# Feed-forward weights read raw for every block and split in place, with part of the inverse's fetch issued by ScalarE

### What does this kernel compute?

```python
# attention, for every t
y[:, :, t] = np.einsum('bhd,bhde->bhe', rt, state)
Sa = np.einsum('bhde,bhe->bhd', state, at)
state = state * wt[:, :, None, :] - np.einsum('bhd,bhe->bhde', Sa, bt) + np.einsum('bhd,bhe->bhde', vt, kt)
# feed-forward layer ("first"), x is 3072 x 320
r = np.maximum(x @ w_in, 0.0)
x = (r * r) @ w_out
# experts
p = domain_probs / (domain_probs.sum(-1, keepdims=True) + 1e-09)
for e in range(E):
    out += p[:, e:e + 1] * (np.maximum(x @ w1[e], 0.0) @ w2[e])
```

### What was edited?

The two scratch tensors, RAW1 and RAW2 and all stores of split weights are gone. Every unit of every block is read raw from `wb` into the low half of its own buffer (U1R and U2R are float32 views of the memory of U1B and U2B). ScalarE then writes the high half and VectorE subtracts in place. ScalarE issues the loads behind the squares, SyncE the first two units. `fill` puts the split of unit g+1's up weights, and of unit g's down weights, behind a `down`. The down weights are laid out with columns 256 to 319 first. Of `bring`, the four transfers of the inverse with h = 0 are issued by ScalarE, at its own place in the sequence and behind its own waits for the saved inverse.

```diff
@@ fill @@
-                    g = at // 2
-                    if at % 2 == 0 and 1 <= g < UNITS - 1:
-                        split_up(g + 1)
-                    if at % 2 == 0 and 2 <= g < UNITS:
-                        split_down(g)
-                    if at % 2 == 1 and 1 <= g < UNITS - 1:
-                        keep_up(g + 1)
-                    if at % 2 == 1 and 2 <= g < UNITS:
-                        keep_down(g)
                 else:
                     down((n - 3) // 2 if n < N_PIECES - 2 else n - N_PIECES // 2)
+                    g, f = divmod((n + 1) // 2, 2)
+                    if n < N_PIECES - 2:
+                        if f == 0 and 2 <= g + 1 < NG:
+                            split_up(g + 1)
+                        if f == 1 and g >= 2:
+                            split_down(g)
@@ begin @@
-                load_raw(0)
+                for g in range(2):
+                    load_raw(g)
...
-                keep_up(0)
-                keep_down(0)
...
-                keep_up(1)
-                keep_down(1)
@@ shared @@
+        def load_up(engine, g):
+            engine.dma_start(U1R[g % 2][:, 1, :], wb[g % UNITS, :, 0:3 * UB_F]
+                             ).then_inc(u1_loaded[g % 2], 16)
+
+        def load_down(engine, g):
+            engine.dma_start(U2R[g % 2][:, :, DM:2 * DM],
+                             wb[g % UNITS, :, 3 * UB_F:UB_N].rearrange("p (f d) -> p f d", d=DM)
+                             ).then_inc(u2_loaded[g % 2], 16)
@@ TensorE, up @@
-                    if g < UNITS:
-                        pe.wait_ge(up_lo, g + 1)
-                    else:
-                        pe.wait_ge(u1_loaded[g % 2], 16 * ((g - UNITS) // 2 + 1))
+                    pe.wait_ge(up_lo, g + 1)
@@ VectorE @@
-                dve.tensor_tensor(u[:, 1, :], RAW1[:, :], u[:, 0, :].bitcast(F32), ALU.subtract).then_inc(up_lo, 1)
+                dve.tensor_tensor(u[:, 1, :], U1R[g % 2][:, 1, :], u[:, 0, :].bitcast(F32),
+                                  ALU.subtract).then_inc(up_lo, 1)
...
-                dve.wait_ge(down_hi, g + 1)
+                dve.wait_ge(down_hi, 2 * g + 2)
@@ ScalarE @@
+            def bring(j):
+
+                act.wait_ge(inv_saved, 64 * (j + 1))
+                if j:
+                    act.wait_ge(corner_b, 2 * j)
+                for par in range(2):
+                    for half in range(2):
+                        rows, cols, to = blocks(par, 0)
+                        rows = slice(rows.start + half, rows.stop, 2)
+                        act.dma_start(LM[j % 3][rows, par, :, :, cols].rearrange("s x g t -> s (x g) t"),
+                                      inverse_dram[j, half, to].rearrange("g i t -> i g t")).then_inc(inv_back, 16)
...
             def split_up(g):
-                act.wait_ge(raw1_loaded, 16 * (g + 1))
-                if g >= 2:
-                    act.wait_ge(up_b, 2 * g - 2)
-                    act.wait_ge(up_stored[g % 2], 16 * (g // 2))
-                act.activation(U1B[g % 2][:, 0, :], RAW1[:, :], ACT.Copy).then_inc(up_hi, 1)
+                act.wait_ge(u1_loaded[g % 2], 16 * (g // 2 + 1))
+                u = U1B[g % 2]
+                act.activation(u[:, 0, :], U1R[g % 2][:, 1, :], ACT.Copy).then_inc(up_hi, 1)
...
+                act.wait_ge(u2_loaded[g % 2], 16 * (g // 2 + 1))
+                u = U2B[g % 2]
+                act.activation(u[:, :, 256:DM], U2R[g % 2][:, :, DM:DM + 64], ACT.Copy).then_inc(down_hi, 1)
+                act.activation(u[:, :, 0:256], U2R[g % 2][:, :, DM + 64:2 * DM], ACT.Copy).then_inc(down_hi, 1)
@@ ScalarE, square @@
-                if f == 1 and UNITS <= g + 2 < NG:
...
-                if f == 0 and g >= UNITS:
...
+                if f == 1 and g + 2 < NG:
+                    load_up(act, g + 2)
+                if f == 0 and g >= 2:
+                    load_down(act, g)
@@ SyncE, bring @@
-                for h in (1, 0):
-                    for par in range(2):
-                        for half in range(2):
-                            rows, cols, to = blocks(par, h)
...
+                for par in range(2):
+                    for half in range(2):
+                        rows, cols, to = blocks(par, 1)
```

More of the change, by code:

```diff
@@ L106, in build @@
         x2_dram = nc.dram_tensor("x2_scratch", [NS, 128, 3, BT], F32).ap()
-        w1b_dram = nc.dram_tensor("w_in_split_scratch", [UNITS, 128, 2, 3 * UB_F], F32).ap()
-        w2b_dram = nc.dram_tensor("w_out_split_scratch", [UNITS, 128, UB_F // 128, 2 * DM], F32).ap()
         sbm = ExitStack()
+        arriving = ExitStack()
+        U1R = [sb(arriving, f"U1R{i}", [128, 2, 3 * UB_F]) for i in range(2)]
+        U2R = [sb(arriving, f"U2R{i}", [128, UB_F // 128, 2 * DM]) for i in range(2)]
+        arriving.close()
         U1B = [sb(sbm, f"U1B{i}", [128, 2, 3 * UB_F], F32R) for i in range(2)]
@@ L126, in build @@
         GF = [sb(sbm, f"GF{i}", [128, BT]) for i in range(2)]
[L127 to L130, removed]
         XT = sb(sbm, "XT", [128, 3, BT])
@@ L199, in build @@
         ended_a = sem("ended_a")
-        raw1_loaded = sem("load_raw_up")
-        raw2_loaded = sem("load_raw_down")
         up_hi = sem("up_weights_hi")
@@ L206, in build @@
         down_lo = sem("down_weights_lo")
-        up_stored = [sem(f"store_up_b{i}") for i in range(2)]
-        down_stored = [sem(f"store_down_b{i}") for i in range(2)]
         u1_loaded = [sem(f"load_up_b{i}") for i in range(2)]
@@ L257, in order @@
                   right_sides=nothing, solve=nothing, update=nothing, attend=nothing, output=nothing,
-                  store_y=nothing, load_raw=nothing, split_up=nothing, split_down=nothing, keep_up=nothing,
-                  keep_down=nothing, load_x=nothing,
+                  store_y=nothing, load_raw=nothing, split_up=nothing, split_down=nothing,
+                  load_x=nothing,
                   split_x=nothing, up=nothing, down=nothing, square=nothing, end_a=nothing, unit_first=nothing,
@@ L533, in own_rows, with blocks @@
             return slice(half * 64, half * 64 + 64)
+        def load_up(engine, g):
[5 more added lines that the diff above has]
+                             ).then_inc(u2_loaded[g % 2], 16)
+        def blocks(par, h):
+            lo = (64 if par == 0 else 0) + h * HALF
+            lane = h * 32 + par * 16
+            return slice(lo, lo + HALF), slice(h * HALF, (h + 1) * HALF), slice(lane, lane + 16)
         block = ctx.enter_context(nc.Block())
@@ L767, in down @@
                 if f == 0:
[L768 to L771, removed]
+                    pe.wait_ge(down_lo, 2 * g + 2)
                 if n == 0 and blk:
@@ L919, in split_up @@
                 u = U1B[g % 2]
-                dve.tensor_tensor(u[:, 1, :], RAW1[:, :], u[:, 0, :].bitcast(F32), ALU.subtract).then_inc(up_lo, 1)
+                dve.tensor_tensor(u[:, 1, :], U1R[g % 2][:, 1, :], u[:, 0, :].bitcast(F32),
+                                  ALU.subtract).then_inc(up_lo, 1)
             def split_down(g):
-                dve.wait_ge(down_hi, g + 1)
-                u, w_raw = U2B[g % 2], RAW2[:, :].rearrange("p (f d) -> p f d", d=DM)
-                dve.tensor_tensor(u[:, :, DM:DM + 64], w_raw[:, :, 256:DM], u[:, :, 256:DM].bitcast(F32),
+                dve.wait_ge(down_hi, 2 * g + 2)
+                u = U2B[g % 2]
+                dve.tensor_tensor(u[:, :, DM:DM + 64], U2R[g % 2][:, :, DM:DM + 64],
+                                  u[:, :, 256:DM].bitcast(F32),
                                   ALU.subtract).then_inc(down_lo, 1)
-                dve.tensor_tensor(u[:, :, DM + 64:2 * DM], w_raw[:, :, 0:256], u[:, :, 0:256].bitcast(F32),
-                                  ALU.subtract).then_inc(down_lo, 1)
+                dve.tensor_tensor(u[:, :, DM + 64:2 * DM], U2R[g % 2][:, :, DM + 64:2 * DM],
+                                  u[:, :, 0:256].bitcast(F32), ALU.subtract).then_inc(down_lo, 1)
             def split_x(blk):
@@ L1137, in split_up @@
             def split_up(g):
-                act.wait_ge(raw1_loaded, 16 * (g + 1))
-                if g >= 2:
-                    act.wait_ge(up_b, 2 * g - 2)
-                    act.wait_ge(up_stored[g % 2], 16 * (g // 2))
-                act.activation(U1B[g % 2][:, 0, :], RAW1[:, :], ACT.Copy).then_inc(up_hi, 1)
-            def split_down(g):
[L1145 to L1150, removed]
+                act.wait_ge(u1_loaded[g % 2], 16 * (g // 2 + 1))
+                u = U1B[g % 2]
+                act.activation(u[:, 0, :], U1R[g % 2][:, 1, :], ACT.Copy).then_inc(up_hi, 1)
+            def split_down(g):
+                act.wait_ge(u2_loaded[g % 2], 16 * (g // 2 + 1))
+                u = U2B[g % 2]
+                act.activation(u[:, :, 256:DM], U2R[g % 2][:, :, DM:DM + 64], ACT.Copy).then_inc(down_hi, 1)
+                act.activation(u[:, :, 0:256], U2R[g % 2][:, :, DM + 64:2 * DM], ACT.Copy).then_inc(down_hi, 1)
             def split_x(blk):
@@ L1219, in _ @@
```

(23 more changed lines are left out.)

### What did one profiled run look like?

How to read it: one execution, slowest core, us unless ns; L and a number is a source line. 1 busy time by engine, 2 the same in 40 slices (tenths; PEclk the granted TensorE clock), 3 DMA queues, 4 the chain that set the end, 5 groups by cost and what they waited for, 6 DMA issues and landing times.

```text
span 1554.8 us, 37159 instructions
## 1 busy us (share of the span) xinstructions
PE 1395.3 (90%) x16320; PEld 1203.2 (77%) x16320; DVE 710.7 (46%) x1017; ACT 425.7 (27%) x733; POOL 370.2 (24%) x731
## 2 busy tenths in 40 slices
PE   3187768889898978999999999999999999999999
PEld 2176656677777757778877889989988998999998
DVE  7836627466374553733345353333333333333333
ACT  1033324333333323334343322121121212121111
POOL 0625337254273361651000011001010101000000
PEclk9997689999999989999999999999999999999999
DMA  5456547867678568565387310001010101000011
GB/s 146 105 153 169 135 93 243 233 190 206 167 209 212 150 175 216 160 185 163 122 293 209 112 38 4 35 0 38 1 38 1 38 1 38 1 1 1 1 45 57
DMA packets 139877, 170.41 MB, mean 110 GB/s; under 512 B 98885, under 2 KB 101957, under 8 KB 138693
## 3 DMA queue, kind: packets, MB, share of 16 engines
q1 hardware_dynamic: 128196, 110.37, 26.3%
q10 hardware_dynamic: 11520, 57.68, 11.6%
HBM read 136.02 MB, written 31.98 MB: 108 GB/s over the span
## 4 chain that ended last, share of the span: by engine, by line
PE 61%; SPq 9%; DVE 8%; DMA 8%; POOL 7%; issue 4%; ACT 1%; DVEq 0%; ACTq 0%; POOLq 0%
PE bank L733 28%; PE bank L741 21%; SPq L1397 4%; PE bank L779 4%; POOL LU L1283 3%; POOL PROD L1281 3%; DMA LM<-inverse_scratch 2%; DVE CI L845 2%; DMA LN<-blocks_scratch 2%; SPq L1353 2%; SPq L1389 1%; PE bank L783 1%; PE bank L567 1%; DVE KBT L856 1%; DMA U2B<-w_out_split_scratch 1%
## 5 line engine op out<-in xcount | busy, mean ns | idle before, releaser
L741 PE MATMUL bank<-UC,HH 128*128 128x320 f32 x1536 | 345.6, 309 | 1.4 <-DVE X L1027 1.4
L733 PE MATMUL bank<-XC_hi,UC 128*128 128x512 f32 x768 | 270.3, 392 | 1.6 <-DVE HL L1052 1.6
L741 PEld LDWEIGHTS bank<-UC,HH 128*128 128x128 f32 x1536 | 258.6, 188 | 3.8 <-DVE X L1027 1.8
L1237 ACT ACTIVATE HH<-bank 128x512 fp32r<-128x512 f32 x192 | 114.3, 599 | 523.4 <-PE bank L733 523.4
L1052 DVE SCALAR_TENSOR_TENSOR HL<-bank,HH 128x512 fp32r<-128x512 f32 x192 | 132.2, 691 | 254.6 <-ACT HH L1237 254.4
L741 PE MATMUL bank<-UC,HL 128*128 128x320 f32 x768 | 236.9, 308 | 0.0
L1299 POOL TENSOR_TENSOR UC<-RAWC,UC 128x2816 fp32r<-128x2816 f32 x8 | 50.2, 6274 | 648.0 <-ACT UC L1205 648.0
L1031 DVE SCALAR_TENSOR_TENSOR X<-bank,P,X 128x320 f32<-128x320 f32 x168 | 92.6, 551 | 171.4 <-PE bank L741 171.4
L733 PEld LDWEIGHTS bank<-XC_hi,UC 128*128 128x128 f32 x768 | 144.1, 188 | 32.9 <-DVE HL L1052 1.8
L733 PE MATMUL bank<-XB_hi,U1B 128*128 128x512 f32 x384 | 152.3, 438 | 17.3 <-DVE XB_lo L935 15.3
L943 DVE SCALAR_TENSOR_TENSOR GF<-bank,RL 128x512 f32<-128x512 f32 x96 | 65.5, 682 | 221.6 <-ACT RL L1168 221.5
(11 more groups left out here) (111 smaller groups left out, 2438.0 us busy)
## 6 DMA issues: line engine op xcount, KB each, us to landing
U1B<-w_in_split_scratch ACTq DMA_DIRECT2D x40, 768.0 KB, 4.9
U2B<-w_out_split_scratch ACTq DMA_DIRECT2D x40, 640.0 KB, 4.9
RAWC<-in_wc SPq DMA_DIRECT2D x8, 1408.0 KB, 6.3
KBT<-in_kb SPq DMA_DIRECT2D x24, 416.0 KB
RV<-in_rv SPq DMA_DIRECT2D x12, 832.0 KB
VU<-in_vn SPq DMA_DIRECT2D x12, 640.0 KB
LN<-blocks_scratch SPq DMA_DIRECT2D x24, 256.0 KB, 4.8
w_in_split_scratch<-U1B SPq DMA_DIRECT2D x8, 768.0 KB, 6.0
```

The costliest lines, as they stand in the source:

```text
L733: t = pe.matmul(bank[i][:, :], lhs, rhs, start=n == 0, stop=n == len(pairs) - 1)
L741: t = pe.matmul(bank[i][:, 0:DM], g[:, f, cols], wt, start=f == 0 and n == 0, stop=f == n_f - 1 and n == 2)
L1237: act.activation(HH[step % 2][:, f, :], bank[i][:, :], ACT.Relu).then_inc(hh_c, 1)
```

### What were the times without the change?

| | before |
|---|---|
| median of the executions | 1553.21 us |
| the profiled execution: its own time | 1556.62 us |
| its span | 1554.8 us |
| TensorE busy | 1395.3 us (90%) |
| VectorE busy | 710.7 us (46%) |
| ScalarE busy | 425.7 us (27%) |
| GpSimd busy | 370.2 us (24%) |
| moved by DMA | 170.41 MB |
| granted TensorE clock, mean | 0.96 |

### Faster or slower?

The edit saved 1.3% of the run time.

The kernel with the change takes 1533.93 us (median of four executions, 1523.82 to 1535.12) where the kernel before takes 1552.05 us in the same comparison: a ratio of 0.9866, 95% interval 0.9821 to 0.9911, about 18 us or 1.3% less. The profiled execution has a span of 1531.1 us.

What follows compares the result with a forecast made beforehand. No single engine was taken to bound about 90 to 865 us, but a chain through SyncE, the inverse's landing, VectorE and TensorE. 1553 less 32 us gains plus 27 costs made 1548, with DMA relief 1544 us; range 1522 to 1568.

Steps and rivals of the forecast that it cites:

- What bounds the stages: Attention, about 90 to 865 us: no single engine; waits run through SyncE's issues, the inverse's landing, VectorE work, then TensorE.
- The move to ScalarE: Ahead of the corner product: four of SyncE's eight inverse issues move, about 2.4 us less; 12 us of wait gained.
- slow matmuls: Right behind the corner product's wait: eight matmuls take 3.54 us where others take about 1.9; 6 us gained.
- Fewer bytes and no stores against the added splits: Weight handling: stores and re-reads go, gaining 8 and 6 us; forty more units are split, costing 24 us.
- the price of the splits in attention: Where VectorE works without a pause, about a third of each stage: 4 us in each of six stages, 24 us.
- ScalarE's wait of 9.9 us for raw weights: ScalarE's wait for raw weights, 9.9 us once, mostly goes as each unit reads half the bytes: 8 us gained.
- The wait for the down weights: TensorE's 7.7 us of waits for U2B mostly go as stores and re-reads go: 6 us gained.
- The last, TensorE-bound stretch: The final stretch of the kernel: the added splits cost nothing there.
- ScalarE waiting in order: ScalarE, waiting in order for the saved inverse, delays some squares: 3 us cost.
- The strongest way to the other side: ScalarE stands at inverse and raw-load waits, VectorE waits: 4 us more in ten stages, 1582 us; slower by over 0.5% 0.20.
- The sum: Whole kernel: 1553 - 32 + 27 = 1548 us, put at 1544 with DMA relief; faster by over 0.5% 0.52.
- relief of the DMA system: Attention stages, DMA at 0.7 share: relief gives some more, taking the forecast from 1548 to 1544 us.

### Why was the prediction right, and which terms were not?

The main cause of the gain is that SyncE's row of transfer issues ahead of the corner product became shorter. That product needs eight transfers of the inverse, and SyncE issued all eight behind four others: 14.3 us of issuing in one stage, 11.0 us at the mean of the twelve, and TensorE's matmuls waited 24.3 us in all ahead of these products. With ScalarE issuing four, the row takes 9.6 us in that stage and 7.2 at the mean, and the wait is 0.2 us. With this move alone, and the weights handled as before, the kernel took 1527.4 us, a ratio of 0.9863 to the kernel before; the whole change has 0.9866. With the four transfers left out altogether the ratio was 0.9806 (1526.8 us) and the wait again 0.2 us, so what counts is the four issues missing from the row, and no second queue is needed for it. By the Trainium skill, "Trainium Kernel Development and Optimization", section "Key Constraints", issuing from several engines at once saves only the sequencer's issue time. The runs agree: the move alone moved the same 170.41 MB, and leaving the four issues out gave at least as much as issuing them from a second engine.

Point by point:

- **What bounds the stages.** Said: a chain of SyncE's issues, the landing of the inverse, a run of VectorE work and then TensorE. Held: shortening the issues shortened the stages.
- **The move to ScalarE.** Forecast: a row 2.4 us shorter in each stage, 12 us of the wait and 6 us of slow matmuls, 18 us together. Measured alone: 21 us by the ratio. Right in mechanism and nearly in size. The row became 3.1 us shorter at the mean with the move alone and 3.8 us with the whole change, somewhat more than four issues of 0.6 us, and with the whole change the last transfer also landed sooner behind it. The wait was read between 300 and 760 us alone (15.2 us); over the whole kernel it was 24.3 us and all of it went, but TensorE's idle time as a whole fell by only 17.6 us with the move alone (159.5 to 141.9 us), so a part came back as other waits. Of groups of eight matmuls at 3.35 to 3.75 us instead of about 2, the chain between 300 and 700 us had eight before and five with the whole change, and TensorE's busy time fell by 6.5 us (1395.3 to 1388.8), so the 6 us were about right.
- **Fewer bytes and no stores against the added splits.** Forecast: gains of 8 and 6 us against costs of 24 and 3, a net loss of 13 us. This step failed. Measured: with the weights read raw and split in every block, and SyncE issuing all eight transfers as before, the kernel was 6.5 us faster than before (ratio 0.9958, 0.9934 to 0.9982), and added to the move it changed the ratio by 0.0003. The mis-sized term is the price of the splits in attention, 24 us for six stages. With no weights loaded or split from the second block on, seven stages together were only 9.5 us shorter, where two executions of the same code differ by 4.4 us. Why TensorE hides so much of them is not shown. What ScalarE's wait of 9.9 us for raw weights had cost is not shown either; its longest such wait is 2.9 us with the change. With splitting once, storing and reading back (ScalarE's share of the fetch as in the change), the same seven stages take 418.7 us, with raw streaming 419.0, so no difference is seen there between the larger transfers and the splits.
- **The wait for the down weights.** The gain of 6 us was taken from 7.7 us of waits for U2B. That figure adds the idle time of two rows of TensorE, 3.3 us ahead of its matmuls and 4.4 us ahead of its weight loads; the wait of the matmuls was 3.3 us, so 6 us could not be had.
- **The last, TensorE-bound stretch.** Forecast: the splits cost nothing, and the waits for the down weights go. This step failed too. The stretch became 7.9 us longer, and is 11.6 us longer than with the move alone (223.0 against 211.4 us). TensorE there waits for VectorE's splits, 8.2 us for the down weights and 4.0 for the up weights; one wait of 6.2 us comes from a 0.29 us subtraction that was held for 5.62 us beside GpSimd's 6.14 us subtraction for the first expert unit. With that operation cut into eleven, the longest such wait was 1.4 us and the stretch 216.0 us.
- **ScalarE waiting in order.** The strongest way to the other side was that ScalarE stands at the inverse wait with squares behind it, 4 us in each of ten stages; the sum took 3 us for it. It did happen in two early stages: ScalarE stood for 11.3 us (to 146.38 us) and 13.9 us (to 209.94 us), and VectorE waited 12.7 us for the square behind the second. TensorE's wait of 11.4 us at that place was there before as well (12.1 us), so no cost is seen. In one later stage the four issues follow one another from 568.90 us while ScalarE's copies go on, and the next square starts at 573.22 us with TensorE as its releaser. (The 1582 us given for this way are a slip of the sum: ten times 4 us on 1544 or 1548 us make 1584 or 1588.)
- **The sum.** 1544 us were forecast, a gain of 9 us; it was 18 us, inside the range. The sign is owed to the move, whose mechanism was right; that the number came as near is in part luck. The misses lie on both sides: the streaming was sized 13 us too dear in all, and within that the last stretch, where a gain of 6 us was forecast and a loss of 7.9 us measured, too cheap. The 4 us taken for relief of the DMA system have no row of their own; streaming alone gave 6.5 us with its splits paid.

What stays open: what the four transfers and ScalarE's issues themselves cost (0.9806 without them and 0.9863 with them on ScalarE, intervals overlapping), how much of the wait was the row itself and how much the late landing behind it, and how the price of the splits divides between ScalarE and VectorE. None of these was tried.

### What carries over to other kernels?

Before counting bytes, read how long the issuing engine's queue needs from the first to the last transfer that a waiting product depends on. Here that row was on the chain, and moving a third of it to another engine's queue gave 1.4%, where fewer bytes alone gave 0.4%. Take the size of a wait from one row of the engine: TensorE's matmuls and weight loads are two rows, and both show the same gap, so that their sum counts it twice (53.3 us for a wait of 24.3). And read it over the whole kernel, not in one window (15.2 us). A small VectorE operation put on TensorE's path has to be checked against long GpSimd operations that can run beside it; cutting the long one removed the hold here, at the price of more time on GpSimd.

### What did the runs show of the hardware?

- The first of SyncE's LM issues behind the four XZ issues takes far longer than the others, which are 0.61 us at the median. The longest per kernel:

```profile
L1397 SPq DMA_DIRECT2D LM<-inverse_scratch x96: 598/611/5092, 69.1 to 721.4; - x96
L1394 SPq DMA_DIRECT2D LM<-inverse_scratch x48: 600/611/3581, 70.3 to 675.3; - x48
```

The first line is the kernel before, the second the one with no weights loaded from the second block on; the whole change has 3.88 us. With 3.58 us still there, the load of the weights cannot be all that holds this issue; what does was not tried.

- A subtraction of 128 columns on VectorE took 5.62 us beside one 6.14 us subtraction on GpSimd, and at most 0.83 us once GpSimd's was cut into pieces of 256 columns (9.92 us for the eleven).
- Behind 4.39 us in which TensorE was busy for 0.42 us, its granted clock was 0.50 to 0.55 for 5.45 us, and a group of eight matmuls took 3.54 us instead of about 2.
- Reading both parts of split weights from DRAM (57.68 MB on ScalarE's queue in the kernel before) and reading them raw with 40 more units of splits (72 us more of VectorE, 60 of ScalarE in the whole kernel) gave the same time for seven attention stages, 418.7 and 419.0 us, where two executions of the same code are 4.4 us apart.
